# Attention and two MLPs: weight residuals moved to one engine, and the prologue's visits and loads placed by a table

**Profile.** The page is one execution under the profiler, slowest core; times in us unless marked ns, Lnnn a source line. Parts: engine busy times, 40 slices in busy tenths (PEclk is TensorE's granted clock), DMA queues, the critical chain, the costliest instruction groups (busy, mean ns, idle before and its releaser), DMA issues.

```text
span 756.1 us, 14577 instructions
## 1 busy us (share of the span) xinstructions
PE 730.0 (97%) x6560; PEld 637.6 (84%) x6560; DVE 248.5 (33%) x390; ACT 191.5 (25%) x399; POOL 194.9 (26%) x170
## 2 busy tenths in 40 slices
PE   5888789999999999999999999999999999999998
PEld 4666678888888888888888888888888888889887
DVE  5867365544554455501101324111111112111111
ACT  4344243322332333312213332111110120120110
POOL 3456043322223222312402331130130131112110
PEclk9999799999999999999999999999999999999999
DMA  9652512221222222040000310000000001001001
GB/s 314 202 167 77 190 39 81 66 83 36 71 72 72 71 71 72 23 168 1 0 1 1 111 56 1 1 35 16 1 25 27 1 1 50 1 1 50 1 1 50
DMA packets 15997, 43.56 MB, mean 58 GB/s; under 512 B 1856, under 2 KB 4672, under 8 KB 15168
## 3 DMA queue, kind: packets, MB, share of 16 engines
q1 hardware_dynamic: 15936, 42.64, 17.1%
HBM read 37.91 MB, written 4.72 MB: 56 GB/s over the span
## 4 chain that ended last, share of the span: by engine, by line
PE 92%; DVE 4%; issue 2%; ACT 1%; POOL 1%; DMA 1%; SPq 0%; DVEq 0%; ACTq 0%; POOLq 0%
PE psum L350 28%; PE psum L352 27%; PE psum L351 27%; PE psum L389 2%; PE psum L360 2%; PE psum L367 2%; PE psum L397 1%; PE psum L377 1%; DVE weights_split L511 1%; DMA xy<-wa 1%; ACT weights_split L627 0%; DVE attention L539 0%; DVE attention L543 0%; DVE xy L573 0%; DVE attention L550 0%
## 5 line engine op out<-in xcount | busy, mean ns | idle before, releaser
L350 PE MATMUL psum<-acts_split,weights_split 128*128 128x460 f32 (+2 forms) x992 | 374.5, 378 | 0.9 <-POOL weights_split L738 0.7
L351 PE MATMUL psum<-acts_split,weights_split 128*128 128x460 f32 (+2 forms) x992 | 370.7, 374 | 0.0
L352 PE MATMUL psum<-acts_split,weights_split 128*128 128x460 f32 (+2 forms) x992 | 370.6, 374 | 0.0
L350 PEld LDWEIGHTS psum<-acts_split,weights_split 128*128 128x128 f32 x992 | 187.4, 189 | 27.4 <-issue 3.0
L351 PEld LDWEIGHTS psum<-acts_split,weights_split 128*128 128x128 f32 x992 | 187.3, 189 | 21.9
L352 PEld LDWEIGHTS psum<-acts_split,weights_split 128*128 128x128 f32 x992 | 187.2, 189 | 22.0
L738 POOL TENSOR_TENSOR acts_split<-gate,acts_split 128x460 fp32r<-128x460 f32 (+1 forms) x70 | 84.0, 1200 | 433.4 <-ACT acts_split L627 433.4
L627 ACT ACTIVATE acts_split<-gate 128x460 fp32r<-128x460 f32 (+1 forms) x70 | 41.2, 589 | 250.1 <-DVE gate L618 154.9
L627 ACT ACTIVATE gate<-psum 128x460 f32<-128x460 f32 (+1 forms) x70 | 38.9, 555 | 125.1 <-PE psum L352 124.9
L593 DVE TENSOR_TENSOR gate<-gate,psum 128x460 f32<-128x460 f32 (+1 forms) x40 | 25.2, 631 | 132.5 <-PE psum L352 132.5
L738 POOL TENSOR_TENSOR acts_split<-xy,acts_split 128x460 fp32r<-128x460 f32 (+1 forms) x40 | 48.4, 1230 | 78.3 <-ACT acts_split L627 78.2
(11 more groups left out here) (44 smaller groups left out, 423.1 us busy)
## 6 DMA issues: line engine op xcount, KB each, us to landing
xy<-wa SPq DMA_DIRECT2D x40, 256.0 KB, 5.8
attention<-qk SPq DMA_DIRECT2D x16, 576.0 KB, 5.4
attention<-v_win SPq DMA_DIRECT2D x16, 384.0 KB, 3.6
attention<-wb SPq DMA_DIRECT2D x6, 1024.0 KB, 4.9
attention<-v_down SPq DMA_DIRECT2D x16, 320.0 KB, 3.2
out_t<-attention SPq DMA_DIRECT2D x16, 230.0 KB, 2.0
out_t<-attention SPq DMA_DIRECT2D x4, 232.0 KB, 2.0
attention<-mask SPq DMA_DIRECT2D x1, 96.0 KB, 4.5
```

What stands on the lines that cost most here:

```text
L350: pe.matmul(out, lhs[:, 0], rhs[:, 0], start=first, stop=False)
L351: pe.matmul(out, lhs[:, 0], rhs[:, 1], start=False, stop=False)
L352: return pe.matmul(out, lhs[:, 1], rhs[:, 0], start=False, stop=last)
```

**Timings so far.**

- median of 3 runs: 761.14 us (757.96 to 762.74)
- the profiled execution: 758.14 us, span 756.1 us
- granted clock, mean: 0.988
- TensorE busy: 730.0 us (97%)
- VectorE busy: 248.5 us (33%)
- ScalarE busy: 191.5 us (25%)
- GpSimd busy: 194.9 us (26%)
- chain that ended last: TensorE 92%, VectorE 4%, issue 2%
- residuals of weight pieces on GpSimd: 24, 1293 ns each

**Computes.**

```python
q_d, k_d, v_d = means over 4 neighbouring positions          # 144 positions
out_d = softmax(scale * q_d @ k_d.T) @ v_d
local = softmax(where(|i - j| < 4, scale * q @ k.T, -1e9)) @ v
x = repeat(out_d, 4) + local                                  # 2304 x 512
h = ((x @ w1) * (x @ w2)) @ w3                                # width 1024
y = h @ w_out                                                 # 512
z = maximum(maximum(y @ u1, y @ u2), y @ u3)                  # width 768
out = z @ u_out                                               # 2304 x 512
```

**Patch.** The weight residuals that VectorE made (w_out and every second piece of w1/w2) are made by GpSimd, which has all 40 then. Where the visits S, T and V of the first four units stand in the list is given by a table (FIRST_VISITS) in place of a fixed pitch of 14, and the softmax steps follow their visit by a fixed distance. The high and low parts of the last eight w3 pieces and of w1/w2 have other positions. The loads behind the first 12 pieces are sorted by position, in place of a list by hand, and the first loads are in another order. Four of the softmax's small operands (the maximum and shifted sum of the downsampled part, the sum and shifted sum of the local part) move from SBUF to unused columns of PSUM.

```diff
@@ -58,28 +58,27 @@
 PROLOGUE = 8 * F1
 PARTS = 4 * F1 + 4 * JO
 
-AT_PROLOGUE = {
-    "S": 0, "T": 8, "V": 12.5,
-    "qk_sum": -3, "down_max": 1, "local_max": 1.2, "scale_down": 4, "scale_local": 5, "x_out": 15,
-    "exp_down": 1.2, "exp_local": 3, "copy_turned": 9.5, "copy_up": 14.5, "v_sum": 2}
-AT_BLOCK = {
-    "S": 0, "T": 5, "V": 8,
-    "qk_sum": -2, "down_max": 0.6, "local_max": 0.8, "scale_down": 3, "scale_local": 4, "x_out": 9.2,
-    "exp_down": 1, "exp_local": 2.2, "copy_turned": 5.8, "copy_up": 8.9, "v_sum": 2}
-
-
-def unit_start(u):
+
+FIRST_VISITS = {"S": [-0.5, 15, 34.5, 47.5], "T": [7, 22, 40.7, 53.7], "V": [12, 31.9, 45.3, 58.3]}
+VISITS = {"S": 0, "T": 5, "V": 8}
+
+FOLLOWS = {
+    "down_max": ("S", 0.6), "local_max": ("S", 0.8), "scale_down": ("S", 3), "scale_local": ("S", 4), "x_out": ("V", 1.2),
+    "exp_down": ("S", 1), "exp_local": ("S", 2.2), "copy_turned": ("T", 0.8), "copy_up": ("V", 0.9), "v_sum": ("S", 3.5),
+    "split_x": ("V", 1.8), "load_qk": ("S", 1.5), "load_v4": ("S", 5), "load_v": ("V", 1.5)}
+
+
+def position(name, u):
+    if name == "qk_sum":
+        return position("V", u - 1) - 0.7 if u else -3
+    visit, late = FOLLOWS.get(name, (name, 0))
     if u < PAIRS:
-        return 14 * u - 0.5
-    return PROLOGUE + PARTS * (u // PAIRS - 1) + 11 * (u % PAIRS) + 1.5
+        return FIRST_VISITS[visit][u] + late
+    return PROLOGUE + PARTS * (u // PAIRS - 1) + 11 * (u % PAIRS) + 1.5 + VISITS[visit] + late
 
 
 def unit_jobs(names):
-    out = []
-    for u in range(UNITS):
-        at = AT_PROLOGUE if u < PAIRS else AT_BLOCK
-        out += [(unit_start(u) + at[name], (name, u)) for name in names]
-    return out
+    return [(position(name, u), (name, u)) for u in range(UNITS) for name in names]
 
 
 def pieces_of_product():
@@ -110,10 +109,19 @@
     out = []
     for k in range(F1):
         out += [(4 * k - 5, ("SPLIT", 2 * k)), (4 * k - 4.9, ("SPLIT", 2 * k + 1))]
-        out += [(4 * F1 + 4 * k - 6, ("SPLIT", 2 * F1 + k))]
-    for f in range(F1):
-        at = 4 * F1 + 6 * f + 3 if f < 4 else PROLOGUE + 3 * (f - 4) + 1.3
-        out += [(at, ("SPLIT", 3 * F1 + 2 * f)), (at + 1.5, ("SPLIT", 3 * F1 + 2 * f + 1))]
+        out += [(25 + 1.55 * k, ("SPLIT", 2 * F1 + k))]
+    for n in range(2 * F1):
+        out.append((max(37.4 + 1.5 * n, 4 * n + 4.6), ("SPLIT", 3 * F1 + n)))
+    return out
+
+
+def loads():
+
+    out = [(at + 1.5, ("PIECE", step[1] + SLOTS)) for at, step in weight_splits() if step[1] + SLOTS < PIECES]
+    for u in range(1, UNITS):
+        out += [(position("load_v4", u - 1), ("V4", u)), (position("load_v", u - 1), ("V", u))]
+        if u >= 2:
+            out.append((position("load_qk", u - 2), ("QK", u)))
     return out
 
 
@@ -122,11 +130,11 @@
     for n in range(NB):
         for p in range(PAIRS):
             if n == 0:
-                at = unit_start(p) + AT_PROLOGUE["x_out"] + 0.5
+                at = position("split_x", p)
             else:
                 at = PROLOGUE + PARTS * (n - 1) + 4 * F1 + 1 + 1.5 * p
                 if LAST_BATCH[n] > LAST_BATCH[n - 1]:
-                    at = max(at, unit_start(4 * LAST_BATCH[n] + p) + AT_BLOCK["x_out"] + 0.6)
+                    at = max(at, position("split_x", PAIRS * LAST_BATCH[n] + p))
             out.append((at, ("SPLIT_X", n, p)))
     return out
 
@@ -198,8 +206,8 @@
         up_t = cut(SD)
         mask = cut(TG * TW).rearrange("p (g k) -> p g k", g=TG)
         ident = cut(P)
-        dmax, dnb, dsum, drc = (cut(DJ) for _ in range(4))
-        lmax, lsum, lrc = (cut(2 * TG).rearrange("p (h g) -> p h g", h=2) for _ in range(3))
+        dnb, dsum, drc = (cut(DJ) for _ in range(3))
+        lmax, lrc = (cut(2 * TG).rearrange("p (h g) -> p h g", h=2) for _ in range(2))
 
         score_d = bank(6)[:, 0:DJ * SD].rearrange("p (j k) -> p j k", j=DJ)
         score_l = psum[:, 512 * 4:512 * 6].rearrange("p (h c) -> p h c", h=2)[:, :, 0:TG * TW].rearrange(
@@ -207,6 +215,10 @@
         turned_d = psum[0:TD, 512 * 6:512 * 8].rearrange("p (k c) -> p k c", k=2)[:, :, 0:DJ * P]
         pv_down = bank(6)[:, 0:SD]
         PV = 256
+
+        dmax, dsum_eps = (bank(6)[:, DJ * (SD + i):DJ * (SD + i + 1)] for i in range(2))
+        lsum, lsum_eps = (bank(4)[:, 400 + 2 * TG * i:400 + 2 * TG * (i + 1)].rearrange("p (h g) -> p h g", h=2)
+                          for i in range(2))
 
         w12 = wr[:, 0:W12].rearrange("p (s f w k c) -> p s f w k c", s=2, f=F1, w=2, k=KD)
         w12_half = wr[:, 0:W12].rearrange("p (s n c) -> p s n c", s=2, n=2 * F1)
...
@@ -294,43 +306,28 @@
                     elif kind == "w3":
                         sp.wait_ge(w3_lo, n + 1)
                     else:
-                        sp.wait_ge((w12_lo_v, w12_lo_g)[n % 2], n // 2 + 1)
+                        sp.wait_ge(w12_lo, n + 1)
                 sp.dma_start(stage_a[m % SLOTS], wa[m]).then_inc(wa_in[m % SLOTS], 16)
 
             load_qk(0)
             load_piece(0)
             load_piece(1)
+            load_piece(2)
             sp.dma_start(mask, mask_in).then_inc(const_in, 16)
-            load_piece(2)
             load_piece(3)
             load_v4(0)
-            sp.dma_start(ident, ident_in).then_inc(const_in, 16)
             load_piece(4)
             load_piece(5)
+            sp.dma_start(ident, ident_in).then_inc(const_in, 16)
             load_v(0)
+            load_piece(6)
+            load_piece(7)
             load_qk(1)
-            for m in range(6, PIECES):
+            for m in range(8, SLOTS):
                 load_piece(m)
-                if m == 15:
-                    load_v4(1)
-                if m == 19:
-                    load_v(1)
-                    load_qk(2)
-                if m == 25:
-                    load_v4(2)
-                if m == 28:
-                    load_v(2)
-                    load_qk(3)
-                if m == 32:
-                    load_v4(3)
-                if m == 36:
-                    load_v(3)
-                    load_qk(4)
-            for u in range(PAIRS, UNITS):
-                load_v4(u)
-                load_v(u)
-                if u + 1 < UNITS:
-                    load_qk(u + 1)
+            run = {"PIECE": load_piece, "QK": load_qk, "V4": load_v4, "V": load_v}
+            for step in in_order(loads()):
+                run[step[0]](*step[1:])
 
             sp.wait_ge(x_ready, UNITS)
             for n in range(F2):
@@ -431,7 +428,7 @@
                 if kind == "L1":
                     f = f_or_j
                     if n == 0 and part == 0:
-                        pe.wait_ge((w12_lo_v, w12_lo_g)[w], f + 1)
+                        pe.wait_ge(w12_lo, 2 * f + w + 1)
                     for k in (2 * part, 2 * part + 1):
                         if f == 0 and w == 0:
                             pe.wait_ge(x_lo, KD * n + k + 1)
@@ -536,9 +533,9 @@
 
             def scale_down(u):
                 dve.wait_ge(dexp_done, u + 1)
-                dve.tensor_scalar(drc, dsum, EPS, float(FACTOR), ALU.add, ALU.mult).then_inc(dsum_shifted, 1)
+                dve.tensor_scalar(dsum_eps, dsum, EPS, float(FACTOR), ALU.add, ALU.mult).then_inc(dsum_shifted, 1)
                 dve.wait_ge(dsum_shifted, u + 1)
-                dve.reciprocal(drc, drc).then_inc(drc_ready, 1)
+                dve.reciprocal(drc, dsum_eps).then_inc(drc_ready, 1)
                 dve.wait_ge(drc_ready, u + 1)
                 dve.tensor_tensor(prob_d, score_d, drc.unsqueeze(2).to_broadcast([P, DJ, SD]),
                                   ALU.mult).then_inc(down_scaled, 1)
...
@@ -572,15 +568,6 @@
                 out = xy[:, T * p + S * b:T * p + S * (b + 1)].rearrange("p (g i s j) -> p g i s j", g=TG, i=TI, j=FACTOR)
                 dve.tensor_tensor(out, local, up, ALU.add).then_inc(x_ready, 1)
 
-            def split_w(m):
-                kind, n = piece_of(m)
-                if kind == "w_out":
-                    dve.wait_ge(w_out_hi, n + 1)
-                    low(w_out_tile(n)[:, 1, :], stage_a[m % SLOTS], w_out_tile(n)[:, 0, :]).then_inc(w_out_lo, 1)
-                elif kind == "w12" and n % 2 == 0:
-                    dve.wait_ge(w12_hi, n + 1)
-                    low(w12_half[:, 1, n, :], stage_a[m % SLOTS], w12_half[:, 0, n, :]).then_inc(w12_lo_v, 1)
-
             def product_low(i):
                 dve.wait_ge(w3o_hi, i + 1)
                 low(w3o[:, 1, i, :], bank(i % 4), w3o[:, 0, i, :]).then_inc(w3o_lo, 1)
@@ -598,10 +585,10 @@
                 low(to[:, 1, :], stage_b[f % STAGES_B], to[:, 0, :]).then_inc(wb_lo, 1)
 
             run = {"qk_sum": qk_sum, "down_max": down_max, "local_max": local_max, "scale_down": scale_down,
-                   "scale_local": scale_local, "x_out": x_out, "SPLIT": split_w, "W3O_OUT": product_low,
+                   "scale_local": scale_local, "x_out": x_out, "W3O_OUT": product_low,
                    "H": gate_product, "SPLIT_WB": split_wb}
```

(23 more changed lines are left out.)

**Estimate beforehand.** It took the first 90.5 us to be bound by TensorE's waits, chiefly a late load, not its own work. Gains of 13 us less 2 given back made minus 11 to 12 us: 749.5 us, range 742 to 759.

**Effect.** Faster: a run takes 2.8% less time than it did.

The changed kernel takes 739.48 us in the median (738.85 to 740.13, 4 runs), the kernel before beside it 760.56 us (757.96 to 762.74, 4 runs): a ratio of 0.9724, 95% interval 0.9691 to 0.9757.

A forecast was written before the change was run, and what follows sets the result against it.

The forecast's parts named there:

- The stall and the low clock behind it: Fourth attention visit: queueing loads by need removes 6.84 us standing still, plus 2 us of slow matmuls after it.
- The other waits of the schedule: Smaller TensorE waits at the second and third attention visit, gone for 2 to 3 us more.
- VectorE freed of its residuals and GpSimd loaded with them: VectorE loses sixteen residuals, about 2 us gained in the first block; GpSimd takes them and gives back 2 us.
- VectorE's term: First MLP column block: one 3.35 us residual held the first gate product; removing it is worth about 2 us.
- given back: Prologue: GpSimd, with some 63 us of work before the fourth column split and least slack, costs 2 us.
- The rival: Prologue: GpSimd's bursts make product steps wait for residuals, the clock falls again, it ends 3 us later, at 764 us.
- the pair of engine terms set to nothing: VectorE's gain of about 2 us in the first block against 2 us that GpSimd gives back.

The follow-up runs named there:

- The whole new schedule alone: Changed kernel with residuals back on VectorE and small softmax operands back in SBUF; only visit table, piece positions and load order new: 744.25 us against 759.38 (0.9796).
- the two other parts alone: Kernel before with all weight residuals on GpSimd and small operands in PSUM; visits, pieces and loads as before: 752.85 us against 759.38 (0.9915).

**Why the direction was right and the size was wrong.**

**The main cause.** The kernel became 21.1 us faster above all because of the new schedule, and half of the gain is a single load that no longer comes late. In the kernel before, the values of the fourth attention unit were queued behind weight pieces that had to wait for a free slot. They were issued at 74.89 us, while TensorE had stood at their visit since 72.69; it stood for 6.84 us, and then ran on a granted clock of 0.50 (80 to 85 us), the lower of its two levels, in steps of 0.43 us instead of 0.23. In the changed kernel the load is issued at 59.67 us and the visit runs at 71.12 without a wait. Moving this one load in the kernel before gave 10.5 us, half of the whole (749.89 against 760.40 us, ratio 0.9861, interval 0.9797 to 0.9926). The whole new schedule alone gave 15.1 us (0.9796), the two other parts alone 6.5 us (0.9915).

**The stall and the low clock behind it** were forecast at 6.84 and 2 us, 9 in all. Moving the load alone gave 10.5, with an interval of 5.6 to 15.4, so this term was right in mechanism and within the interval in size. The 2 us of low clock counted only the matmuls of the product. The value matmuls of the visit ran slowly too, 1.57 and 1.16 us where the changed kernel takes 1.08 and 0.64: another 1.0 us.

**The other waits of the schedule** were forecast at 2 to 3 us. The schedule alone less the one load is 15.1 - 10.5 = 4.6 us, a difference of two differences with several us of uncertainty. Putting the visits back to their old places cost between 2.0 us (profiled execution) and 6.6 us (median). How the rest divides between visits, pieces and the order of the first loads stays open.

**VectorE freed of its residuals and GpSimd loaded with them: the step that failed.** The forecast gave the first 2 us, from one residual of 3.35 us in the first column block, and had GpSimd give 2 us back, together nothing. With residuals and small operands both put back, the changed kernel took 744.25 instead of 739.48 us, 4.8 us more, and TensorE's waits in the first 112 us added up to 14.0 us instead of 9.2; on the old schedule the two parts gave 6.5. Three things were wrong. First, the small operands in PSUM had no term at all in the sum, and putting them alone back in SBUF cost 3.8 us. Second, VectorE's term rested on a misread row. The residual of 3.35 us (99.52 to 102.87 us) did not hold the gate product, which had run at 97.70; behind it stood the softmax, and TensorE's transposes waited 2.47 us for that. The schedule alone removes this wait, so it is no gain of the engines in the changed kernel. Where they do remove it, on the old schedule, the first column block became 3.9 us shorter, about twice what was forecast. What VectorE's residuals cost there is small, 2.6 us by the medians and 0.6 by the traces, and the part of it that the traces show is at the very start: the first residual stood ahead of the sum over queries and keys, and TensorE's first wait was 8.0 us and is 5.9. Third, nothing was given back: GpSimd is busy for 14.92 of the 15 us from 60 to 75 us, yet in the first 100 us TensorE waited only 1.0 us for its weight residuals. Of the w1 and w2 pieces fourteen had been counted as work that must be done ahead of the last column split; they do not hold TensorE as long as each is done before its own product.

The forecast also held that TensorE is busy throughout behind the start of the first column block and that nothing changes there. The trace has the 2.47 us of standing still there, and 3.8 of the 17.8 us between the two traces come behind that start.

**The mechanism of the small operands** was in the profile before, in the mean times of one: 594 ns for the operation on 3 numbers that scales the maximum (its shortest took 168), where the changed kernel, from PSUM, takes 161. Here are two groups of the costliest of the kernel before, then one of the changed kernel, each over the first 300 us (mean ns of one behind the busy time):

```profile
L523 DVE TENSOR_SCALAR attention<-attention 128x3 f32<-128x3 f32 x15 | 8.9, 594 | 0.5
L511 DVE TENSOR_TENSOR weights_split<-xy,weights_split 128x512 fp32r<-128x512 f32 x12 | 17.3, 1446 | 14.1 <-ACT weights_split L627 14.1
```

```profile
L520 DVE TENSOR_SCALAR attention<-psum 128x3 f32<-128x3 f32 x16 | 2.6, 161 | 0.5
```

A residual on VectorE took 0.69 us when GpSimd was idle, and 5.63 us in the run of five GpSimd residuals from 69.02 to 75.24 us: it began at 70.16 and ended at 75.79. With the operands back in SBUF, the operation on three numbers took 3.99 us and ended 0.04 us behind GpSimd's run. The Trainium skill ("SBUF — State Buffer", Who interferes with whom) says that a VectorE instruction with two SBUF inputs contends with a GpSimd instruction that reads SBUF, that a tensor_scalar can contend in a two-port mode, and that the one that issues first holds the shared ports for the whole instruction while the other is fully blocked. These traces agree that such operations stand still, and go further than the page's "whole instruction": both waits lasted over several GpSimd instructions in a row. The page also says that tensor_reduce never contends on trn2; the trace agrees, with 1.31 us for the sum over queries and keys inside a GpSimd run and 1.35 outside one.

**The sum and the range.** The forecast was 9 for the load, 2 to 3 for other waits, 2 for VectorE and 2 given back, 11 to 12 us. The runs have 10.5, 4.6 and 4.8, 19.9 us; the remaining 1.2 us is the difference between the kernel before in the two measurements (760.56 and 759.38 us). So about half of the 9.6 us that were missed, 4.8 us, is the pair of engine terms set to nothing, and the rest is waits that were sized too small. The range of 742 to 759 us was laid around that sum and ended 2.5 us short. The rival, bursts of residuals on GpSimd that starve the product and end at 764 us, did not come about. The changed kernel and the kernel before also differ in their spread: 738.85 to 740.13 us against 757.96 to 762.74. The profiled execution of before, 758.14 us, was one of its shorter ones; so the two traces show 17.8 us of the 21.1, and the other 3 us stand in no trace here.

**What to carry to other kernels.**

When one queue issues all loads and some of them wait for a slot, look at each stall for the issue time of what it waited for: a load behind a blocked one is late even with the DMA engines idle (from 66 to 70 us, while the blocked loads of the kernel before stood in the queue, they moved nothing). Where VectorE and GpSimd work side by side, compare the mean time of one small VectorE operation with its shortest; a mean of 594 ns against a shortest of 168 was time lost behind GpSimd here, and moving an operand to PSUM took that away without moving any work (3.8 us of the kernel's time). Before forecasting that a newly loaded engine gives time back, list which of its results TensorE really waits for and by when, instead of adding up its busy time. And when a long operation is to be priced, read in the trace who waited for it: here the 3.35 us of one residual cost TensorE 2.47 us through the softmax behind it, and another part of the change removed that wait as well.

**What the hardware showed that was not expected.**

In these traces the time that a blocked VectorE operation waits is set by GpSimd's unbroken run of instructions, and not by the one it met: 3.99 us behind a run of GpSimd whose instructions take 1.2 to 1.3 us each, and 5.63 us behind five of them. The same small operation took 0.16 us where it fell between two runs of GpSimd and 3.56 us where it met a run of three, so how GpSimd's work is bunched matters and not only how much there is of it. Not all operations on SBUF are held: VectorE's transpose of 128x384 from SBUF to SBUF took 0.58 us and a reduction 1.31 us, both begun inside the run of four residuals from 14.52 to 19.55 us in the changed kernel.
